# One score product for both parts of k, its halves joined by ScalarE copies and VectorE additions

**Trace summary.** One profiled execution on the slowest core, in us unless ns is written; L12 is line 12 of the kernel. 1 busy time (PEld: TensorE's weight loads), 2 busy tenths in 40 slices (PEclk: granted clock), 3 DMA queues, 4 the chain that ended last, 5 costly groups with the idle time before them and its releaser, 6 DMA issues.

```text
span 1127.0 us, 18280 instructions
## 1 busy us (share of the span) xinstructions
PE 1109.9 (98%) x6167; PEld 1016.4 (90%) x6167; DVE 858.0 (76%) x1192; ACT 598.2 (53%) x1266; POOL 602.0 (53%) x489
## 2 busy tenths in 40 slices
PE   8899999999999999999999999999999999999998
PEld 7799999999999999999999998888888888888886
DVE  7787587887787797885875526569877788897688
ACT  7685576575675675674753325424424344345231
POOL 5796566675675676775755424236323354343233
PEclk9899999999999999999999999999999999999999
DMA  9441254443543544532426027666688666667455
GB/s 275 137 141 61 90 169 155 170 153 127 179 164 132 199 158 152 187 130 89 151 84 251 2 73 273 188 200 191 191 275 263 192 199 189 192 214 248 161 156 187
DMA packets 84875, 190.06 MB, mean 169 GB/s; under 512 B 5952, under 2 KB 11072, under 8 KB 84800
## 3 DMA queue, kind: packets, MB, share of 16 engines
q1 hardware_dynamic: 67648, 151.29, 42.4%
q10 hardware_dynamic: 17152, 37.75, 9.7%
HBM read 147.07 MB, written 41.94 MB: 168 GB/s over the span
## 4 chain that ended last, share of the span: by engine, by line
PE 90%; DVE 5%; ACT 3%; issue 2%; DMA 0%; ACTq 0%; SPq 0%; DVEq 0%
PE p_y L1296 7%; PE p_h L1274 7%; PE p_y L1297 7%; PE p_y L1298 7%; PE p_h L1275 7%; PE p_h L1276 7%; PE p_y L1308 6%; PE p_y L1306 6%; PE p_y L1307 6%; PE p_pair L1308 3%; PE p_h L1308 3%; PE p_pair L1307 3%; PE p_pair L1306 3%; PE p_h L1306 3%; PE p_h L1307 3%; PE p_pair L1250 2%
## 5 line engine op out<-in xcount | busy, mean ns | idle before, releaser
L580 POOL TENSOR_TENSOR gs_lo<-hidden,gs_hi 128x1024 fp32r<-128x1024 f32 x60 | 155.5, 2596 | 269.2 <-ACT gs_hi L796 269.2
L497 POOL TENSOR_TENSOR g_lo<-g_raw,g_hi 128x384 fp32r<-128x384 f32 x112 | 120.7, 1078 | 175.9 <-ACT g_hi L670 175.8
L1296 PE MATMUL p_y<-g_hi,w_hi 128*128 128x384 f32 x512 | 177.4, 347 | 2.1 <-DVE g_raw L926 1.4
L1274 PE MATMUL p_h<-x_hi,w_hi 128*128 128x384 f32 x504 | 173.4, 344 | 0.0
L1297 PE MATMUL p_y<-g_lo,w_hi 128*128 128x384 f32 x512 | 172.5, 337 | 0.0
L1298 PE MATMUL p_y<-g_hi,w_lo 128*128 128x384 f32 x512 | 172.4, 337 | 0.0
L1275 PE MATMUL p_h<-x_lo,w_hi 128*128 128x384 f32 x504 | 168.9, 335 | 0.0
L1276 PE MATMUL p_h<-x_hi,w_lo 128*128 128x384 f32 x504 | 168.9, 335 | 0.0
L670 ACT ACTIVATE g_hi<-g_raw 128x384 fp32r<-128x384 f32 x128 | 67.4, 527 | 174.8 <-DVE g_raw L926 172.3
L791 ACT ACTIVATE hidden<-hidden 128x1024 f32<-128x1024 f32 x48 | 50.9, 1061 | 153.0 <-DVE hidden L1026 153.0
L1306 PE MATMUL p_y<-gs_hi,down_ring 128*128 128x512 f32 x336 | 130.8, 389 | 0.0
(11 more groups left out here) (159 smaller groups left out, 2655.1 us busy)
## 6 DMA issues: line engine op xcount, KB each, us to landing
up_ring<-pairs SPq DMA_DIRECT2D x84, 512.0 KB, 3.7
down_ring<-pairs SPq DMA_DIRECT2D x84, 512.0 KB, 3.7
pairs<-pair_split ACTq DMA_DIRECT2D x16, 1024.0 KB, 5.0
qkv_raw<-qkv SPq DMA_DIRECT2D x28, 576.0 KB, 3.8
qkv_other<-qkv SPq DMA_DIRECT2D x28, 576.0 KB, 3.8
pairs<-pair_split ACTq DMA_DIRECT2D x16, 768.0 KB, 3.8
w_ring<-weights SPq DMA_DIRECT2D x16, 512.0 KB, 5.0
w_raw<-halves ACTq DMA_DIRECT2D x16, 512.0 KB, 5.8
```

The costliest lines, as they stand in the source:

```text
L497: pool.tensor_tensor(g_lo[:, f % GRING, :], g_raw[:, f % 2, :], g_hi[:, f % GRING, :], ALU.subtract).then_inc(g_lo_done, 1)
L580: pool.tensor_tensor(gs_lo[:, j], source, gs_hi[:, j], ALU.subtract).then_inc(gs_lo_pool, 1)
L1274: pe.matmul(o, w_hi[:, f, cols], x_hi[:, c, :], start=(c == 0), stop=False)
L1296: pe.matmul(o, w_hi[:, f, cols], g_hi[:, s, :], start=(f == 0), stop=False)
```

**Timings so far.**

| what | value |
|---|---|
| time, median of 3 (lowest to highest) | 1127.73 us (1127.5 to 1127.88) |
| the profiled execution: time, span | 1128.59 us, 1127.0 us |
| busy share of the span: PE, PEld, DVE, ACT, POOL | 98%, 90%, 76%, 53%, 53% |
| chain that ended last: PE, DVE, ACT | 90%, 5%, 3% |
| busy in the stretch 140 to 300 us: PE, DVE, ACT, POOL | 160.00, 128.51, 105.66, 107.25 us |
| busy in the stretch 680 to 1127 us: PE, DVE, ACT, POOL | 442.68, 354.60, 181.10, 175.67 us |
| granted clock, mean | 0.996 |

**Computes.**

```python
# attention: for every chunk of 32 queries, 8 memory keys and the keys from 16 before to 8 after the chunk
scores = scale * np.matmul(q_c, k_full.transpose(0, 1, 3, 2))
scores = scores - np.max(scores, axis=-1, keepdims=True)
a = np.exp(scores)
a = a / (np.sum(a, axis=-1, keepdims=True) + 1e-09)
out[:, :, c_start:c_end] = np.matmul(a, v_full)
...
# its result goes through two feed-forward layers, x (3072 x 512), hidden width 2048
h = x @ w_in
g = np.maximum(h, 0.0) + alpha * np.minimum(h, 0.0)
x = g @ w_out
h = x @ w_in2
out = (h * (1.0 / (1.0 + np.exp(-1.702 * h)))) @ w_out2
```

**Patch.** The two parts of k lie side by side in one tile, `qk_split`. A window's queries go against both in one product of 256 columns, where two products of 128 columns added up in PSUM before, so the scores of a head come in two halves that fill both banks of `p_pair`. ScalarE copies the low half of each bank to SBUF, scaled, while VectorE masks the high half of the other bank; VectorE then adds the copy and takes the maxima. The mask stands ahead of the same step's `leaky`; where a score product follows an "up" step with a "down" step behind it, the addition and the maxima are put into the next step, behind the split of the previous head's transposed tile. The transposes move from the third to the last quarter of their step and wait for the next head's mask and copies. In the first tile every head's scores come one step later than in the other tiles.

```diff
@@ -84,6 +84,7 @@
 
 SCORES_AT = [2, 5, 8, 11, 14, 17, 20, 23]
 TURN_LAG, VALUE_LAG = 4, 5
+FIRST_SCORES = [s + 1 for s in SCORES_AT]
 HALF = NW // 2
 LAST_UP = STEPS.index(("up", FB - 1))
 NEXT_GROUP_AT = LAST_UP + 2
@@ -159,9 +160,8 @@
         x_parts = y_out
 
         raw_of = [qkv_raw, qkv_other]
-        qk_hi = at("qk_hi", place["qkv_raw"], [P, 2, VO], F32R)
-        k_lo = at("k_lo", place["qk_hi"], [P, 2, NW * WK], F32R)
-        v_split = at("v_split", place["k_lo"], [P, VRING, NW, 2, D], F32R)
+        qk_split = at("qk_split", place["qkv_raw"], [P, 2, VO + NW * WK], F32R)
+        v_split = at("v_split", place["qk_split"], [P, VRING, NW, 2, D], F32R)
         score_rows = at("score_rows", place["v_split"], [P, NW, WK])
         prob_rows = at("prob_rows", place["score_rows"], [P, NW, WK])
         pt = at("pt", place["prob_rows"], [P, NW, 2, WQ], F32R)
...
@@ -219,6 +220,7 @@
         scores, probs = score_rows[0:WQ], prob_rows[0:WQ]
         products_of = p_pair[:, :].rearrange("p (b n) -> p b n", b=2)[:, :, 0:HALF * 2 * WQ].rearrange(
             "p b (w a q) -> p b w a q", w=HALF, a=2)
+        scores_of = p_pair[0:WQ, :].rearrange("p (b w a k) -> p b w a k", b=2, w=HALF, a=2)
         score_bank, turn_bank = [p_score, p_y[0]], [p_turn, p_y[1]]
         first_bank = [p_h[0], p_h[1], p_y[2], p_y[3]]
 
...
@@ -328,17 +332,14 @@
 
             return [h for h, s in enumerate(SCORES_AT) if s + lag == step]
 
-        def first_mask(step):
-
-            return [h for h, s in enumerate(SCORES_AT) if s + (h == 1) == step and h]
-
-        def exps_at(step, first):
-
-            return [h for h, s in enumerate(SCORES_AT) if s + ([0, 2][h] if first and h < 2 else 1) == step]
-
-        def first_scores(step):
-
-            return [h for h, s in enumerate(SCORES_AT) if s + (h == 1) == step]
+        def heads_at(step, lag, first):
+
+            return [h for h, s in enumerate(FIRST_SCORES if first else SCORES_AT) if s + lag == step]
+
+        def shift_late(step, first):
+
+            steps = FIRST_STEPS if first else STEPS
+            return steps[step][0] == "up" and steps[step + 1:step + 2] != [] and steps[step + 1][0] == "down"
 
         def up_bank_first(f, first):
 
@@ -481,7 +482,7 @@
 
             def split_kv(g, h, raw):
                 pool.wait_ge(qkv_hi_done, g + 1)
-                pool.tensor_tensor(k_lo[:, h % 2, :], raw[:, KO:VO], qk_hi[:, h % 2, KO:VO], ALU.subtract)
+                pool.tensor_tensor(qk_split[:, h % 2, VO:], raw[:, KO:VO], qk_split[:, h % 2, KO:VO], ALU.subtract)
                 pool.tensor_tensor(v_split[:, h % VRING, :, 1, :], raw[:, VO:QKV].rearrange("p (w d) -> p w d", w=NW),
                                    v_split[:, h % VRING, :, 0, :], ALU.subtract).then_inc(kv_lo_done, 1)
 
...
@@ -608,7 +609,7 @@
                     act.wait_ge(score_ready, g - 1)
                 if not (isinstance(g, int) and g < HEADS + VRING):
                     act.wait_ge(head_ready, g - VRING + 1)
-                act.activation(qk_hi[:, h % 2, :], raw[:, 0:VO], ACT.Copy)
+                act.activation(qk_split[:, h % 2, 0:VO], raw[:, 0:VO], ACT.Copy)
                 act.activation(v_split[:, h % VRING, :, 0, :], raw[:, VO:QKV].rearrange("p (w d) -> p w d", w=NW),
                                ACT.Copy).then_inc(qkv_hi_done, 1)
 
@@ -652,6 +653,15 @@
                                products_of[0:D], ACT.Copy)
                 act.activation(x_parts[rows, 2, :].rearrange("p (b w q) -> p b w q", b=2, w=HALF),
                                products_of[D:P, :, :, 0, :], ACT.Copy).then_inc(parts_copied, 1)
+
+            def copy_low(g):
+                act.wait_ge(score_ready, g + 1)
+                act.wait_ge(low_added, g - HEADS)
+                act.activation(low_rows[:, HALF:NW, :], scores_of[:, 1, :, 1, :], ACT.Copy,
+                               scale=SCALE).then_inc(half_copied, 1)
+                act.wait_ge(half_masked, g - HEADS + 1)
+                act.activation(low_rows[:, 0:HALF, :], scores_of[:, 0, :, 1, :], ACT.Copy,
+                               scale=SCALE).then_inc(low_copied, 1)
 
             def split_x(t, c, n):
                 act.wait_ge(head_taken, n)
@@ -740,11 +750,13 @@
                     act.activation(table_probe[:, :], alpha_sb[:, 0:1], ACT.Gelu_apprx_sigmoid)
                 for k, (kind, f) in enumerate(FIRST_STEPS if first else STEPS):
                     if attention:
-                        for h in after(k, TURN_LAG):
+                        for h in heads_at(k, 0, first):
+                            copy_low(g0 + h)
+                        for h in heads_at(k, TURN_LAG, first):
                             split_turned(g0 + h)
-                        for h in exps_at(k, first):
+                        for h in heads_at(k, 1, first):
                             exponentials(g0 + h, probs, scores)
-                        for h in after(k, VALUE_LAG):
+                        for h in heads_at(k, VALUE_LAG, first):
                             copy_parts(g0 + h, h, t)
                     for b in range(FB):
                         if first and g_hi_at(b) == k:
...
@@ -890,6 +902,24 @@
                 dve.tensor_reduce(row_shift[:, s, :], into[:, :, :], AX.X, ALU.max,
                                   negate=True).then_inc(shifted, 1)
 
+            def mask_merged(g, part):
+                dve.wait_ge(score_ready, g + 1)
+                dve.wait_ge(exp_done, g)
+                dve.scalar_tensor_tensor(out=scores[:, 0:HALF, :], in0=scores_of[:, 0, :, 0, :], scalar=SCALE,
+                                         in1=mask[:, bass.ds(part, HALF), :], op0=ALU.mult,
+                                         op1=ALU.add).then_inc(half_masked, 1)
+                dve.wait_ge(half_copied, g - HEADS + 1)
+                dve.scalar_tensor_tensor(out=scores[:, HALF:NW, :], in0=scores_of[:, 1, :, 0, :], scalar=SCALE,
+                                         in1=mask[:, bass.ds(part + HALF, HALF), :], op0=ALU.mult,
+                                         op1=ALU.add).then_inc(masked, 1)
+
+            def shift_merged(g):
+                dve.wait_ge(low_copied, g - HEADS + 1)
+                dve.wait_ge(masked, g + 1)
+                dve.tensor_tensor(scores[:, :, :], scores[:, :, :], low_rows[:, :, :], ALU.add).then_inc(low_added, 1)
+                dve.wait_ge(low_added, g - HEADS + 1)
+                dve.tensor_reduce(row_shift[:, 0, :], scores[:, :, :], AX.X, ALU.max, negate=True).then_inc(shifted, 1)
+
             def normalise(g, rows, s=0):
                 dve.wait_ge(exp_done, g + 1)
                 dve.tensor_scalar(row_total[:, s, :], row_sum[:, s, :], 1e-9, None, ALU.add).then_inc(sum_guarded, 1)
@@ -976,12 +1006,15 @@
                 g0 = HEADS * t + HEADS
                 for k, (kind, f) in enumerate(FIRST_STEPS if first else STEPS):
                     if attention:
-                        for h in after(k, 2):
+                        for h in heads_at(k, 2, first):
                             normalise(g0 + h, probs)
-                        for h in after(k, TURN_LAG):
+                        for h in heads_at(k, 0, first):
+                            mask_merged(g0 + h, (t + 1) % TPB)
+                        for h in heads_at(k, TURN_LAG, first):
                             split_turned(g0 + h)
-                    if first and k == SCORES_AT[0]:
-                        mask_scores(g0, 1, scores, p_score)
+                    if attention and k and shift_late(k - 1, first):
+                        for h in heads_at(k, 1, first):
+                            shift_merged(g0 + h)
                     if kind == "up":
                         leaky(FB * t + f, f, first)
                     if attention and not first and k == 0:
@@ -990,8 +1023,8 @@
                         if first and g_lo_at(b) == k:
                             split_g(FB * t + b, b)
                     if attention:
-                        for h in first_mask(k) if first else after(k, 0):
-                            mask_scores(g0 + h, (t + 1) % TPB, scores, p_score)
+                        for h in () if shift_late(k, first) else heads_at(k, 0, first):
+                            shift_merged(g0 + h)
                         for h in splits(k - 1):
                             split_q(g0 + h, h, raw_of[h % 2])
                     if attention and k == LAST_UP:
@@ -1209,10 +1242,9 @@
                 if copied > 0:
                     pe.wait_ge(parts_copied, copied)
                 for w in range(NW):
-                    q = qk_hi[:, h % 2, QO + w * WQ:QO + (w + 1) * WQ]
-                    o = p_score[0:WQ, w * WK:(w + 1) * WK]
-                    pe.matmul(o, q, qk_hi[:, h % 2, KO + w * WK:KO + (w + 1) * WK], start=True, stop=False)
-                    last = pe.matmul(o, q, k_lo[:, h % 2, w * WK:(w + 1) * WK], start=False, stop=True)
```

(25 more changed lines are left out.)

**Effect.** Change in run time: +9.0%.

The changed kernel takes 1228.03 us (1227.53 to 1233.68, five executions) against 1127.85 us, a ratio of 1.0896 (1.0882 to 1.0911). It is 100 us slower; the prediction was 1180 us, with 1205 us as its upper bound. The profiled execution is the one of 1233.68 us, so sums over the trace come out 5.7 us above the median.

The account below looks back on a forecast made before the run. TensorE was taken to set the time in the first 680 us, without idle stretches to give. Waits of 62 us less 8 us saved make 54 us more, giving 1180 us, between 1134 and 1205, with chance 0.82 for slower.

Parts of the forecast that it names:

- The saving: TensorE's products of a head: four wider ones instead of eight save 0.15 us for each of 56 heads, 8 us.
- The chain from one head's scores to the next: Next scores wait for ScalarE's copy of the previous head's parts: 2.3 us for each of about 27 pairs, 62 us.
- two lengthenings: Where scores follow an "up" step: `leaky` about 1.1 us later, exponentials another 2.0 us; 3.1 us together before slack.
- the 2.0 us a pair: Maxima wait for the transposed tile's split, the addition and the reduction, so exponentials and copy of parts come 2.0 us later.
- The 1.1 us that the early mask adds: VectorE masks two halves before `leaky`, so `leaky` and the ScalarE splits queued behind it come about 1.1 us later.
- The addition, put at about 0.7 us: VectorE's addition of the low half, between the transposed tile's split and the reduction: about 0.7 us.
- a wait of the value products: Alternative with a smaller loss: only the value products wait, about 0.8 us a pair, near 1142 us; no separate chance given.

**Why the direction was right and the size too small.**

**The main cause.** The change put more work, and a worse order of it, on a chain through VectorE and ScalarE that had almost no slack, 0.14 us between the end of a copy and the product that needs it, and TensorE, which was busy 98% of the span, waits for its end. Both parts cost much. With all of the change's work but the order of before the kernel took 1181.5 us against 1228.0 us, so the order costs 46.5 us. With the wide products alone, the low half left out, it took 1120.9 us, so joining the halves costs 60.6 us in the order of before. With the 6.9 us that the wide products save these make up the 100 us; that the sum closes says nothing more, as each run differs from the next by one of its terms.

**About half of the order's 46.5 us is clock.** In the profiled executions the shortfall of the granted clock from 1.00, times the length of the stretch, makes 28 us from 140 to 700 us in the changed kernel and 5 us with the order of before. On the kernel before, the same order without any added work cost 42.5 us (1170.3 against 1127.8), with the clock at 1.00 from 60 to 780 us. So the two prices of the order agree partly by luck.

**The saving, forecast at 8 us, is 6.9 us net.** It is measured with the wide products alone, where TensorE is busy 11.8 us less, and where the transposes, which then wait for the next head's mask, wait 8.9 us instead of 2.5 us.

**The chain from one head's scores to the next, forecast at 2.3 us of waiting for each of 27 pairs, 62 us.** The size was right: in the changed kernel TensorE waits 40.1 us ahead of score products for the copy of parts and 19.3 us ahead of value products, 59.4 us or 2.2 us a pair. Of its two lengthenings only one stands. Undoing just the late addition and maxima gave 1178.0 us, 50 us less; undoing in addition the early mask and low copies gave 1181.5 us, nothing more. The 50 us are close to the 2.0 us a pair forecast for this step, but some 22 of them are clock. The 1.1 us that the early mask adds to one chain relieves another: the transposes, which write a bank that holds the next head's scores, wait 5.6 us for its mask where mask and copies come early and 39.1 us where they come behind `leaky` and the split of g. The addition, put at about 0.7 us, took 0.94 us in the mean of 56.

**What failed is that the sum ended with that chain.** It counted waits only, and of one kind; a wait of the value products stood in it as another way for the kernel to go, not as a part of the same way. Missing were three terms, put at nothing:

- The transposes' wait for the next head's mask and copies, named in the change and given no price: 9.1 us in the changed kernel.
- The clock. After some of the idle stretches the granted clock falls to 0.50, and the products that follow take twice as long. Over the seven stretches of 80 us from 140 to 700 us it averaged 0.94, 0.91 and five times 0.96; their shortfall from 1.00, times 80 us, makes 28 us. As a check, TensorE is busy 1135.3 us in the changed kernel and 1098.1 us with the wide products alone, 37 us more for the same 5943 instructions. The other 9 us probably come with the waits themselves, as the order alone added 8.7 us of busy time at a clock of 1.00; this is not shown. The page "TensorE: Matmul & The Clock Gate" of the Trainium skill, Part 1, says that the array's clock is gated to half unless activity releases it. By that rule, the trace agrees: 0.50 right behind 4 us with 1.05 us of work, and 1.00 again later. Waiting alone did not do it: with the order alone TensorE waited 34.0 us ahead of score and value products, at most 1.3 us at a time, and the clock stayed at 1.00.
- Pauses of ScalarE at and just behind the start of a turn of its loop. They make TensorE wait 8.7 us for g_lo, in three waits, and 5.1 us in two waits ahead of score products, 13.8 us together.

The three make about 51 us. With the chain 3 us below its forecast and the saving 1 us below its own, 1180 us become 1229 us, against 1228.0 us measured. That it fits so closely is in part luck: the idle sums are those of an execution 5.7 us above the median, and some of the clock's shortfall lies in idle time.

**The rival, that the added work overloads VectorE and ScalarE,** was not in the prediction and is half true. With the order of before, ScalarE's copies without the addition cost 35 us, of which 9.7 us are waits that its pause brings, and the addition without the copies 30 us. The shares of busy time would not have shown it: VectorE is busy 72% of the span in the changed kernel, 76% before. The additions matter because VectorE runs in order, and mask, `leaky` and normalisation of neighbouring heads stand in one queue.

**What to carry to other kernels.**

When a change lengthens a chain between engines, look at the timeline for the slack that chain has now: 0.14 us between a copy's end and the product that needs it was the warning here, with VectorE busy 76% of the span. Then sum all the waits that the new order and the new semaphores bring to the engine that sets the time, one after the other in the same period, and allow for what its clock may lose after them, which was 28 us here. A saving on that engine should also be weighed against what it puts on the queues of the others: 6.9 us saved net by wider products were paid with 60.6 us for joining their halves.

**What the hardware showed that was not expected.**

ScalarE stopped at the start of turns of its loop over the tiles. The rows are from its timeline in the changed kernel; the copies of a tile's results end at 230.4 us, and the next turn's first instruction starts 3.58 us later with no wait to explain it.

```profile
228.71 1.64 ACT L686 ACTIVATE y_out<-p_y 128x384 f32<-128x384 f32 x4 [0.82 <-DVE pair_split L996]
233.94 0.94 ACT L680 ACTIVATE g_hi<-g_raw 128x384 fp32r<-128x384 f32 x2 [3.58 <-issue]
```

The loop has four turns, and so returns to its start three times. In sum, ScalarE lost 10.6 us in three such pauses at L680, in the changed kernel, 14.1 us in four with the order of before, and 10.8 us in three with the copies alone. The pauses at this line are absent, with TensorE's wait for g_lo, from both runs without the 112 copies. The packets of one instruction queue go along: 42 with the copies, 25 in the kernel before and 26 with the addition alone. The page "Runtime: NRT & Kernel Launch" of the Trainium skill, section "Instruction fetch mechanics", says that a taken branch to code outside what the engine holds makes it wait for a fetch. By that rule, the trace agrees for the three pauses at a turn's first instruction, in place and in packets; that a shorter loop with the copies in it would lose the pause was not tried.

The changed kernel has four more pauses, 12.9 us, ahead of the first low copy of a turn (L660), which stands right behind the issue of a transfer on ScalarE's queue (L704). The first of them is shown with what it led to.

```profile
ACT low_rows L660 <- issue: 12.9, 4, 4.0
...
136.67 3.82 ACTq L704 DMA_DIRECT2D w_raw<-halves  x1
140.67 0.38 ACT L660 ACTIVATE low_rows<-p_pair 96x256 f32<-96x256 f32 x1 [4.00 <-issue]
...
146.22 0.72 POOL L486 TENSOR_TENSOR v_split<-qkv_other,v_split 128x256 fp32r<-128x256 f32 x1
...
147.03 1.14 PE L1246 MATMUL p_pair<-qk_split 128*96 128x256 f32 x4 [3.44 <-issue]
```

The copy starts when ScalarE has stood still for 4.00 us, and behind it come the mask of the second half, `leaky`, ScalarE's splits and GpSimd's split of v; the next score products need that split and start 0.09 us after its end. Another such wait, of 1.68 us at 439.20 us, follows the pause that ends at 432.83 us. Why ScalarE stops there is open: the first time the issue itself took 3.82 us, the other three times it took 0.38 us and ScalarE stood still before it, and in the kernel before two issues of the same transfer took 1.25 and 2.05 us.
